# Attention in front of two dense stages: turning and weighing two pairs of units at a time

### Which function is being tuned?

```python
# q, k, v: (2, 8, 768, 64); proj: (64, 6)
q_bits = (q @ proj > 0);  k_bits = (k @ proj > 0)        # 6-bit buckets
mask   = q_bucket[..., :, None] == k_bucket[..., None, :]
scores = where(mask, q @ k.T / 8, -1e9)
attn   = softmax(scores)                                 # over 768 keys
x      = attn @ v                                        # -> (2, 768, 512)
x      = (sigmoid(causal_conv5(x)) * (x @ w_val)) @ w_out
u      = x + real(fft(fft(x, axis=1), axis=2))
un     = (u - mean) / sqrt(var + 1e-6)
out    = u + relu(un @ w_ch1) @ w_ch2
```

### Which lines change?

The turns of two pairs follow each other in one step of every two, and V of two pairs in the other step. The order on ScalarE and VectorE is changed to fit: in a step with turns ScalarE empties two turned banks before its first exponential. Banks, buffers and waits inside the functions stay as they are.

```diff
@@ ScalarE @@
                 if i % 2 == 0:
+                    if 0 <= i < UNITS and i % 4 == 0:
+                        take_turned(i // 2, 0)
+                        take_turned(i // 2, 2)
                     if 0 <= i + S_LEAD < UNITS:
                         exps(i + S_LEAD)
-                    if 0 <= i < UNITS:
-                        take_turned(i // 2, 0)
+                    if 0 <= i < UNITS and i % 4 == 0:
+                        take_turned(i // 2 + 1, 0)
                     if 0 <= i + S_LEAD < UNITS:
                         exps(i + S_LEAD + 1)
-                    if 2 <= i < UNITS:
+                    if 0 <= i < UNITS and i % 4 == 0:
+                        take_turned(i // 2 + 1, 2)
+                    if 0 <= i < UNITS and i % 4 == 2:
                         other_half(i // 2 - 1)
-                    if 0 <= i < UNITS:
-                        take_turned(i // 2, 2)
+                        if i < UNITS - 2:
+                            other_half(i // 2)
@@ VectorE @@
                 if i % 2 == 0:
                     if 0 <= i + S_LEAD < UNITS:
                         maximum(i + S_LEAD)
-                    if 0 <= i - 4 < UNITS:
-                        take_sums((i - 4) // 2)
                     if 0 <= i + S_LEAD < UNITS:
                         maximum(i + S_LEAD + 1)
-                    if 0 <= i < UNITS:
+                    if 0 <= i < UNITS and i % 4 == 0:
                         take_turned(i // 2)
+                        take_turned(i // 2 + 1)
+                    if 0 <= i < UNITS and i % 4 == 2:
+                        take_sums(i // 2 - 1)
+                        if i < UNITS - 2:
+                            take_sums(i // 2)
+                    if i == UNITS + 2:
+                        take_sums(PAIRS - 1)
@@ TensorE @@
                     scores(i + S_LEAD)
                     scores(i + S_LEAD + 1)
-                if 0 <= i:
+                if 0 <= i and i % 4 == 0:
                     turn_probs(i // 2)
+                    turn_probs(i // 2 + 1)
                 if hash_at(i) is not None:
                     hash_pair(hash_at(i))
                 ...
-                if 2 <= i:
+                if 0 <= i and i % 4 == 2:
                     weigh_v(i // 2 - 1)
+                    if i < UNITS - 2:
+                        weigh_v(i // 2)
```

### What does the profiler show before the change?

One profiled execution on the slowest core, in us unless ns is written; L12 is line 12 of the kernel. 1 busy time (PEld: TensorE's weight loads), 2 busy tenths in 40 slices (PEclk: granted clock), 3 DMA queues, 4 the chain that ended last, 5 costly groups with the idle time before them and its releaser, 6 DMA issues.

```text
span 632.3 us, 10049 instructions
## 1 busy us (share of the span) xinstructions
PE 611.5 (97%) x3684; PEld 530.5 (84%) x3684; DVE 345.7 (55%) x561; ACT 299.9 (47%) x579; POOL 193.3 (31%) x197
## 2 busy tenths in 40 slices
PE   5899999999999999999999899999999999999997
PEld 5677777877787777888989799899999999999996
DVE  6666788878788795799458874221321232121112
ACT  5687979797788885744446432311121121111100
POOL 0624345264657392265164953310000000000000
PEclk9999999999999999999999999999999999999999
DMA  8937575656554513000132700000000100010001
GB/s 209 249 93 191 127 206 139 191 130 182 153 147 110 134 50 119 1 1 1 52 150 62 265 8 1 1 17 32 0 0 0 50 0 0 0 51 0 2 1 50
DMA packets 26601, 50.16 MB, mean 79 GB/s; under 512 B 6016, under 2 KB 10368, under 8 KB 26560
## 3 DMA queue, kind: packets, MB, share of 16 engines
q1 hardware_dynamic: 26480, 49.43, 27.8%
q10 hardware_dynamic: 80, 0.20, 0.1%
HBM read 24.99 MB, written 3.19 MB: 45 GB/s over the span
## 4 chain that ended last, share of the span: by engine, by line
PE 76%; DVE 9%; issue 5%; SPq 3%; DMA 3%; ACT 2%; POOL 1%; DVEq 0%; ACTq 0%; POOLq 0%
PE psum L1303 61%; PE psum L1396 7%; PE psum L1379 6%; DVE x_lo L1055 1%; DMA a2k<-hash_bits 1%; DVE gate L1047 1%; DMA rec_b<-rec_dram 1%; DVE neg_max L1008 1%; ACT probs L727 1%; DVE fold L1118 1%; DMA qk_raw<-in_qk 1%; DVE g_lo L1068 1%; DVE un L1209 1%; PE psum L1522 1%; ACT pt L735 1%
## 5 line engine op out<-in xcount | busy, mean ns | idle before, releaser
L1272 DVE SCALAR_TENSOR_TENSOR h_lo<-psum,h_hi 128x384 fp32r<-128x384 f32 x64 | 35.7, 558 | 170.3 <-ACT h_hi L945 170.3
L945 ACT ACTIVATE h_hi<-psum 128x384 fp32r<-128x384 f32 x64 | 31.5, 491 | 177.9 <-PE psum L1303 177.9
L1008 DVE TENSOR_REDUCE neg_max<-psum 128x1 f32<-128x770 f32 x96 | 91.0, 953 | 30.0 <-PE psum L1303 29.2
L727 ACT ACTIVATE probs<-psum,neg_max 128x768 f32<-128x768 f32 x96 | 86.5, 901 | 21.2 <-DVE neg_max L1008 21.0
L1303 PE MATMUL psum<-unt_hi,w_hi 128*128 (+1 forms) x256 | 87.0, 340 | 0.6 <-DVE unt_lo L1217 0.6
L1303 PE MATMUL psum<-unt_lo,w_hi 128*128 (+1 forms) x256 | 86.2, 337 | 0.0
L1303 PE MATMUL psum<-unt_hi,w_lo 128*128 (+1 forms) x256 | 85.9, 336 | 0.0
L1303 PE MATMUL psum<-w_lo,h_hi 128*128 128x512 f32 x192 | 75.9, 395 | 0.0
L1303 PE MATMUL psum<-w_hi,h_lo 128*128 128x512 f32 x192 | 75.8, 395 | 0.0
L1303 PE MATMUL psum<-w_hi,h_hi 128*128 128x512 f32 x192 | 74.6, 389 | 0.0
L1303 PE MATMUL psum<-a1k,a1q 128*128 128x384 f32 x192 | 71.1, 370 | 3.5 <-DMA a2k<-hash_bits 2.9
(11 more groups left out here) (137 smaller groups left out, 1094.6 us busy)
## 6 DMA issues: line engine op xcount, KB each, us to landing
w_raw<-in_w SPq DMA_DIRECT2D x8, 1024.0 KB, 7.6
qk_raw<-in_qk SPq DMA_DIRECT2D x16, 384.0 KB, 5.0
a1k<-qk_hi SPq DMA_DIRECT2D x31, 192.0 KB, 3.3
a2q<-qk_hi SPq DMA_DIRECT2D x16, 192.0 KB, 3.6
a2k<-qk_lo SPq DMA_DIRECT2D x16, 192.0 KB, 3.8
v<-in_v SPq DMA_DIRECT2D x16, 192.0 KB, 3.7
rec_b<-rec_dram SPq DMA_DIRECT2D x16, 192.0 KB, 3.8
out<-y SPq DMA_DIRECT2D x12, 256.0 KB, 2.1
```

The source lines that it names most:

```text
L727: act.activation(halves(probs[u % PBUF][:, :]), ring("s", u), ACT.Exp, bias=neg_max[:, col:col + 1], accum_out=den[:, col:col + 1]).then_i ...
L945: act.activation(h_hi[:, (j % 2) * HALF:(j % 2 + 1) * HALF], psum[:, j % 2, 0:HALF], ACT.Relu).then_inc(h_hi_ready, 1)
L1008: dve.tensor_reduce(neg_max[:, col:col + 1], psum[:, bank:bank + 2, 0:HALF + 1], AX.XY, ALU.max, negate=True).then_inc(max_done, 1)
L1272: dve.scalar_tensor_tensor(h_lo[:, half], psum[:, j % 2, 0:HALF], 0.0, bits(h_hi[:, half]), ALU.max, ALU.subtract).then_inc(h_lo_ready, 1)
```

### How fast was the old version?

| | before |
|---|---|
| median of 3 runs | 636.67 us (633.95 to 636.77) |
| profiled execution | 634.05 us, span 632.3 us |
| TensorE busy | 611.5 us (97%) |
| VectorE busy | 345.7 us (55%) |
| ScalarE busy | 299.9 us (47%) |
| GpSimd busy | 193.3 us (31%) |
| chain that ended last | TensorE 76%, VectorE 9%, issue 5% |

### Did it help?

The edit cost 11.9% of the run time.

| | before | after |
|---|---|---|
| median | 636.72 us (633.95 to 636.81, 4 runs) | 712.07 us (708.8 to 714.05, 4 runs) |
| ratio to before, 95% interval | | 1.119 (1.1133 to 1.1247) |
| profiled execution, span | 632.3 us | 707.0 us, of an execution of 708.8 us |
| TensorE busy | 611.5 us (97%) | 629.0 us (89%) |
| TensorE idle (span less busy) | 20.8 us | 78.0 us |

The change makes the kernel 12% slower. VectorE and ScalarE do the same work as before (344.4 and 299.6 us busy). Of the 74.7 us by which the span of the profiled execution grew, 57.2 us are time in which TensorE stands idle, and 17.5 us are longer busy time of TensorE.

A forecast was written before the change was run, and what follows sets the result against it. TensorE was taken as the limit in the attention stage. Two waits, together 2.7 us per two pairs, 24 times, gave 65 us; splitting and hashing added 10, saved switches returned 3: 636.7 + 72 = 709 us, range 682 to 732.

The forecast's parts named there:

- The first of its two waits: Second V of a run on TensorE waits for copy and sum of the first: 1.5 us per two pairs.
- The second wait: Second S behind the turns waits on TensorE for score banks, as ScalarE empties two turned banks first: about 1.2 us.
- splitting and hashing: Splitting and hashing on the same engines as the attention chain, claimed to add perhaps 10 us.
- The saved switches: Fewer switches between kinds of matmuls on TensorE, at most some 0.1 us each, claimed to give 3 us back.
- The other side: Copy and sum slip under the first V, exponentials keep ahead of S; only saved switches count: about 633 us, faster 0.03.

### Why was the prediction right?

The forecast was 709 us with a range of 682 to 732; 712.07 us were measured, 75.4 us over before. The first of its two waits was right in its mechanism and its size. The second was right in its mechanism, but far smaller than forecast, and that the total came out is in part luck.

**Main cause: a run of two V with one PSUM bank to write to.** The second V must wait until ScalarE has copied and VectorE has added the first, and both stand behind the last exponential of that step. Shown: TensorE waits 38.1 us before V in the trace after (0.9 us before). With a second bank for V (odd pairs written into the first turned bank, and the next turns there waiting for the second sum) V waits 0.0 us and the kernel takes 674.74 us, 37.3 us less, half of the 75.4 us. That the gain is nearly the whole wait is chance: 12 us of new waits before turns, S and hash products are set against it, while TensorE's busy time is shorter too and the executions differ in their clock (0.981 to 0.990 with one bank, 0.990 to 0.994 with two). The two profiled executions, both at 0.990, differ by 30.5 us. So the second bank is worth 30 to 37 us.

**The sum for this wait held term by term.** The prediction added one maximum, one exponential, copy, sum and hand-overs to 3.0 us from the end of S, less 1.5 us that the first V covers. In an ordinary pass of the trace after, S ends at 194.05 us and the second V starts at 197.08: 3.03 us, with 1.57 us idle. Over 23 runs the mean is 38.1 / 23 = 1.66 us: 0.92 where hash products lie between S and V and give the other engines time, up to 2.9 where ScalarE splits the next heads ahead of the exponentials. 1.5 times 24, 36 us, were forecast.

**The second wait, of S on late exponentials, was 5.1 us and not 29.** The prediction let S stand 1.2 us per two pairs behind two emptied banks and two exponentials, 3.0 us from the end of the first turns, and gave 10 us to splitting and hashing. The chain was about as long as that, but TensorE came to S later than reckoned. The lines of that pass ahead of its last S and its two V (L1389 turns, L1313 S, L727 the exponential):

```profile
188.54 2.01 PE L1389 MATMUL psum<-ident,probs 128*128 128x128 f32 x16
190.98 1.09 PE L1389 MATMUL psum<-ident,probs 128*128 128x128 f32 x8 [0.44 <-DVE pt L1020]
191.83 0.42 PE L1313 MATMUL psum<-a1k,a1q 128*128 128x384 f32 x1
192.04 0.90 ACT L727 ACTIVATE probs<-psum,neg_max 128x768 f32<-128x768 f32 x1
```

The first 12 of the turns end at about 189.95 (estimate, 1.41 us as before), the second exponential at 192.94. But the turns themselves wait 0.44 us in between, since three turned banks serve two pairs and VectorE empties the middle one behind two maxima; so the second S, at 193.09, has 0.31 us left to wait: 0.75 us in two places, where the sum had 1.2 in one. Over the whole trace S waits 5.1 us on exponentials, the turns 6.7 us on VectorE, the hash products 6.2 us on exponentials, S 6.0 us on the bits of the hash: 24.0 us, where 29 + 10 = 39 were forecast.

**What filled the gap was not in the sum.** The span of the profiled execution grew by 74.7 us: 37.2 us are waits before V, 20.0 us all other waits (some that the kernel before had are taken off), and 17.5 us are longer busy time of TensorE. The forecast's 36 + 39 - 3 = 72 us had nothing for the last. The granted clock accounts for about 7 us of it (below). The rest, about 10 us, wasn't separated; with a clock of 1.000 TensorE was still busy 7.1 us longer than before with the turns alone in runs (and a third set of buffers for them), and 8.5 us longer with V alone in runs and two banks.

**The waits are tied to each other.** With the turns alone in runs and a third set of buffers the kernel takes 669.78 us, 33 us over before. When the exponentials were put first on ScalarE, S waited 0.3 us for them and the turns 18.5 us for the first turned bank, and the kernel took 717.85 us. Turned banks, score banks and the order on ScalarE act on one wait, and this order only decided which row shows it.

**The saved switches, 3 us, were nearly nothing.** A V run of 24 without a wait takes 2.74 us to the next S, where two runs of 12 took 2.88 us (1.44 from 159.96 to the next S at 161.40, in the trace before). But V now follows products of the other kind, and that costs 0.27 us from start to start instead of 0.17. In the kernel with a second place for V, the last product before V, the run, and the next S:

```profile
164.80 0.33 PE L1314 MATMUL psum<-qk_lo,ph_hi 128*128 128x384 f32 x1
164.97 0.34 PE L1314 MATMUL psum<-qk_hi,ph_lo 128*128 128x384 f32 x1
165.24 2.81 PE L1409 MATMUL psum<-pt,v 128*64 128x256 f32 x24
167.98 0.44 PE L1314 MATMUL psum<-a1k,a1q 128*128 128x384 f32 x1
```

Two gains of 0.07 us and one loss of 0.1 us leave 0.04 us per run in the pass shown, about 1 us in 24 runs (an estimate).

**Not in the sum: the clock.** The mean granted clock of the changed kernel is 0.990 in the profiled execution and 0.981 in the slowest, so its lower level costs up to 707 x 0.010 = 7 us in the one and 712 x 0.019 = 14 us in the other (estimates from the means). In the profiled execution there are four such drops, each beside one of the longer waits before V (2.27 to 2.87 us), and the V runs behind them took 2.72 to 2.83 us in place of 1.52, 5.0 us together. So a part of the clock's cost comes with the main cause. No run separated it.

**The other side,** copy and sum slipping in under the first V, could not come about with one bank: the copy reads what that V has just written. Even where ScalarE had nothing left to do, in the passes with hash products, the second V waited 0.92 us; in the ordinary pass ScalarE was on the second exponential for 0.5 us more.

What stays open: how the 38 us over before that remain with a second bank for V (674.74 against 636.72) divide among score banks, turned banks, busy time and clock. The trace lists the waits, but each of them moves when another is taken away: V alone in runs costs 51 us with one bank (687.79), 37 us with two (673.88), turns alone 33 us, and these don't add up to 75.

### What carries over to other kernels?

Before joining two uses of one buffer into one run, look at what lay between them: here S and turns of the next pair hid the way through exponential, copy and sum, and joined, a wait of 1.66 us on average came 23 times. Count the buffers at the run's new length (one bank for two V, three banks for two turned pairs, two sets for three pairs in flight), since a saving of at most 0.1 us per switch pays for none of these waits. To take such a wait out, try another place before another order: a second bank took 37 us away, the one new order on ScalarE that was run took nothing. And when a total agrees with a forecast, look at its terms: here one of the two waits was a sixth of its forecast, and busy time that nobody had reckoned with stood in for it.

### What did the runs show of the hardware?

TensorE's granted clock fell in the middle of a busy stage. The kernel after, in steps of 2 us: busy time, instructions, granted clock, DMA.

```profile
124.00:126.00 2.00, 1.62 (x13) 1.00 0.00 0
126.00:128.00 2.00, 0.00 (x0) 0.97 0.00 0
128.00:130.00 2.00, 1.86 (x10) 0.50 0.00 0
130.00:132.00 2.00, 2.00 (x11) 0.68 0.00 0
132.00:134.00 2.00, 2.00 (x18) 1.00 0.23 43
```

A wait of 2.53 us before V is followed by the level of 1.2 GHz; the V behind it took 2.83 us in place of 1.52, then the clock came back to 2.4 GHz. The Trainium skill, TensorE: Matmul & The Clock Gate, section "What's actually happening", says that the clock events it measured showed only two settings, 1.2 and 2.4 GHz; this trace agrees, with 0.50 and 1.00 (0.97 and 0.68 are means over a step with both). In the four executions of the changed kernel time and mean clock go together: 708.8 us at 0.990, 710.56 at 0.986, 713.57 at 0.983, 714.05 at 0.981.

The length of a single wait doesn't decide it. In the changed kernel a wait of 2.27 us before the V at 88.67 us was followed by no drop (that V took 1.51 us), one of 2.27 us before the V at 168.68 was (2.73 us). With the second bank, drops followed waits of 1.7 to 2.0 us; the kernel before has a wait of 2.5 us on a DMA and a mean of 0.999. Two kernels whose longest waits in the stage were 1.8 us (turns alone with three sets) and 1.4 us (V alone with two banks) had 1.000 in the profiled execution, 0.995 to 0.997 in the others. What is shown is that a wait can cost more than its length, through the matmuls behind it.
